# Attention: seven slices of 128 keys for a pair's probabilities, one mix per step, and new orders on the engines

### What does this kernel compute?

```python
# 4 x 12 heads, 448 positions, head size 64
q_n, k_n = (rmsnorm(q, g_q), rmsnorm(k, g_k))
scores = 1.0 / np.sqrt(64) * np.matmul(q_n, k_n.transpose(0, 1, 3, 2))
attn = np.exp(scores - np.max(scores, axis=-1, keepdims=True))
attn = attn / (np.sum(attn, axis=-1, keepdims=True) + 1e-09)
x = np.matmul(attn, v)          # rows of 12*64 features
x = _moe_ref(x=x, ...)          # one of 8 experts per row; not touched here
return _moe2_ref(x=x, ...)      # not touched here
```

### Which lines change?

The exponentials of a query tile are written with both heads side by side, 896 keys in a row. They are turned as seven slices of 128 keys (three into one bank, four into the other) in place of eight of 112. The mix has three slices for each head, side by side in TensorE's columns, and one slice that both heads share, against a V tile with zeros off its two blocks. K is loaded in the order of keys that this needs, in pieces of one row, and V by four DMAs a pair. All slices of the mix of a pair stand in the middle of one step. TensorE, VectorE, ScalarE and GpSimd have new orders within a step: among them GpSimd now squares pair n+3 before it takes the roots of pair n+2, and VectorE sums pair n+3 (not n+2) in step n, ahead of the maximum of tile 2. The order of SyncE's loop stays.

```diff
@@ buffers and loads
-        V = sb("V", [P, 2, 2, NT, D])
+        V = sb("V", [128, 2, 2, A_SLICES, D])
+        V_both = sb("V_both", [128, 2, 2 * D])
-        PR = sb("PR", [P, 2, NT, S])
-        PT = sb("PT", [P, 2, 2, NT, S])
+        PR = sb("PR", [P, NT, 2, S])
+        PT = sb("PT", [128, 2, NT, SLICES * P])
...
             def load_qk(it, n):
-                    for i, x in enumerate((q_h, k_h)):
-                        sp.dma_start(raw[:, s, i, :, :], x[heads_of(it, n), :, :].rearrange("h p x -> p h x"))\
-                            .then_inc(qk_in[s], 16)
+                    sp.dma_start(raw[:, s, 0, :, :], q_h[heads_of(it, n), :, :].rearrange("h p x -> p h x"))\
+                        .then_inc(qk_in[s], 16)
+                    sp.dma_start(keys_to(s), k_t[:, key_tiles_of(it, n), :]).then_inc(qk_in[s], 16)
...
             def load_v(it, n):
                     if there(it, n - 2):
                         sp.wait_ge(mixed, p - 1)
-                    sp.dma_start(V[:, s, :, :, :].rearrange("p h t d -> p h (t d)"),
-                                 v_h[heads_of(it, n), :, :].rearrange("h p x -> p h x")).then_inc(v_in[s], 16)
+                    for h in range(2):
+                        v_head = v_h[head_of(it, n, h), :, :].squeeze(0)
+                        own = v_head[h * SHARED:h * SHARED + A_SLICES * 128, :]
+                        shared = v_head[S - SHARED:S, :] if h == 0 else v_head[0:SHARED, :]
+                        sp.dma_start(V[:, s, h, :, :], own.rearrange("(a r) d -> r a d", r=128)).then_inc(v_in[s], 16)
+                        sp.dma_start(V_both[h * D:(h + 1) * D, s, h * D:(h + 1) * D], shared).then_inc(v_in[s], 16)
...
             for n in range(-2, PAIRS):
                 load_v(0, n + 1)
                 load_qk(0, n + 4)
                 write_x(n - 2)
@@ GpSimd's step (roots is the first half of what over_rms was)
             def step(it, n):
-                x_squares(it, n - 3)
-                if n != -2:
+                if isinstance(it, int) and n == -1:
+                    roots(it, 1)
+                    over_rms(it, 1)
+                    squares(it, 2)
+                elif n != -2:
+                    squares(it, n + 3)
+                    roots(it, n + 2)
+                    x_squares(it, n - 3)
                     over_rms(it, n + 2)
-                    squares(it, n + 3)
                 weight_quarters(it, n)
@@ VectorE's step
+                pair_squares(it, n - 4)
+                over_den(it, n - 1)
                 row_max(it, n, 0)
+                low(it, n + 1, 0, QL, QH, q_lo, q_hi)
                 row_max(it, n, 1)
-                low(it, n + 1, 0, QL, QH, q_lo, q_hi)
+                if isinstance(it, int) and n == 1:
+                    sums(it, 3, 0)
+                    sums(it, 3, 1)
+                if n > -1:
+                    sums(it, n + 3, 0)
+                    sums(it, n + 3, 1)
+                row_max(it, n, 2)
                 b_copy(it, n - 1, 3)
-                if n > -1:
-                    sums(it, n + 2, 0)
-                    sums(it, n + 2, 1)
                 low(it, n + 1, 1, KL, KH, k_lo, k_hi)
-                row_max(it, n, 2)
                 x_rows_out(it, n - 2)
                 row_max(it, n, 3)
+                b_copy(it, n, 1)
                 logits(it, n - 2)
-                b_copy(it, n, 1)
-                over_den(it, n - 1)
-                pair_squares(it, n - 3)
@@ ScalarE's step
+                b_copy(it, n - 1, 2)
                 a_copy(it, n - 1, 2)
-                b_copy(it, n - 1, 2)
                 high(it, n + 1, 0, QH, q_hi, q_turned)
                 exp(it, n, 0)
+                exp(it, n, 1)
+                out_T(it, n - 2)
                 a_copy(it, n - 1, 3)
-                exp(it, n, 1)
                 high(it, n + 1, 1, KH, k_hi, k_turned)
-                out_T(it, n - 2)
@@ TensorE: transposes of the probabilities, mix, step
-                for i in range(NT):
-                    cols = slice(i * P, (i + 1) * P)
-                    last = nc.tensor.transpose(tpa[0:P, cols], PR[:, 0, j, cols], c.ident[0:P, 0:P])
+                probs = PR[:, j, :, :].rearrange("p h s -> p (h s)")
+                for i in range(A_SLICES):
+                    last = nc.tensor.transpose(tpa[:, i * P:(i + 1) * P], probs[:, i * 128:(i + 1) * 128], c.ident[0:P, 0:P])
...
-                for h in range(2):
-                    last = nc.tensor.matmul(mix_bank(it, n)[h * D:(h + 1) * D, 0:S], V[:, s, h, i, :],
-                                            PT[:, s, h, :, i * P:(i + 1) * P], start=(i == 0), stop=(i == NT - 1))
+                if i < A_SLICES:
+                    for h in range(2):
+                        at = (h * (A_SLICES + 1) + i) * P
+                        nc.tensor.matmul(bank[h * D:(h + 1) * D, 0:S], V[:, s, h, i, :], PT[:, s, :, at:at + P],
+                                         start=(i == 0), stop=False)
+                else:
+                    nc.tensor.matmul(bank[:, 0:S], V_both[:, s, :], PT[:, s, :, SPLIT_AT:SPLIT_AT + P],
+                                     start=False, stop=True).then_inc(mixed, 1)
...
             def step(it, n):
-                scores(it, n, 0)
-                scores(it, n, 1)
-                turn_probs(it, n - 1, 2)
-                turn(it, n + 1, 0)
-                turn_probs(it, n - 1, 3)
-                mix(it, n - 2, 2)
-                mix(it, n - 2, 3)
-                    turn(it, n + 1, 1)
-                turn_probs(it, n, 0)
-                scores(it, n, 2)
-                scores(it, n, 3)
-                turn_rows(it, n - 2)
-                route(it, n - 2)
-                turn_probs(it, n, 1)
-                mix(it, n - 1, 0)
-                mix(it, n - 1, 1)
+                turn_probs(it, n - 1, 2)
+                turn(it, n + 1, 0)
+                scores(it, n, 0)
+                scores(it, n, 1)
+                for i in range(A_SLICES):
+                    mix(it, n - 2, i)
+                scores(it, n, 2)
+                mix(it, n - 2, A_SLICES)
+                turn_probs(it, n - 1, 3)
+                turn(it, n + 1, 1)
+                turn_rows(it, n - 2)
+                turn_probs(it, n, 0)
+                scores(it, n, 3)
+                turn_probs(it, n, 1)
+                route(it, n - 2)
```

More of the change, by code:

```diff
@@ L61 @@
 HT = PART // 2
+SLICES = 2 * S // 128
+A_SLICES = SLICES // 2
+SPLIT_AT = A_SLICES * P
+SHARED = S - A_SLICES * 128
 SLOTS2 = 36
@@ L207, in attention @@
     q_h = q.rearrange("b h (p t) d -> (b h) p (t d)", t=NT)
-    k_h = k.rearrange("b h (p t) d -> (b h) p (t d)", t=NT)
-    v_h = v.rearrange("b h (p t) d -> (b h) p (t d)", t=NT)
+    k_t = k.rearrange("b h (t p) d -> p (b h t) d", t=NT)
+    v_h = v.rearrange("b h s d -> (b h) s d")
     with ExitStack() as ctx:
@@ L348, in heads_of, with head_of, key_tiles_of, keys_to @@
             return bass.ds(4 * it + 2 * n, 2)
+        def head_of(it, n, h):
+            return bass.ds(4 * it + 2 * n + h, 1)
+        def key_tiles_of(it, n):
+            return bass.ds(2 * NT * (2 * it + n), 2 * NT)
+        def keys_to(s):
+            return raw[:, s, 1, :, :].rearrange("p h (t d) -> p (h t) d", d=D)
         block = ctx.enter_context(nc.Block())
@@ L409, in weight_corners @@
                         load_corners(sp, (step + 1) % GROUPS, w_l2, c.raw0, c.raw0_in)
+            sp.wait_ge(fixed, 6)
             for n in range(-2, PAIRS):
@@ L441, in squares, with roots @@
                         nc.gpsimd.tensor_tensor(sq[:, s, i, :], x, x, ALU.mult).then_inc(squared, 1)
-            def over_rms(it, n):
+            def roots(it, n):
                 if there(it, n):
@@ L455, in over_rms @@
                         pool.wait_ge(pool_step, 2 * p - 2)
+            def over_rms(it, n):
+                if there(it, n):
+                    p, s = 2 * it + n, n % 2
                     if there(it, n - 2):
@@ L556, in _ @@
             nc.vector.memset(quarter_eps[:, :], 0.25 * D * 1e-6).then_inc(fixed, 1)
+            nc.vector.memset(V_both[:, :, :], 0.0).then_inc(fixed, 1)
             def row_max(it, n, j):
@@ L581, in b_copy @@
                     dve.wait_ge(b_turned, 4 * p + j + 1)
-                    nc.vector.tensor_copy(PT[:, n % 2, 1, j, :], tpb[0:P, 0:S]).then_inc(b_out_dve, 1)
+                    nc.vector.tensor_copy(PT[:, n % 2, j, SPLIT_AT:], tpb[:, 0:S]).then_inc(b_out_dve, 1)
             def x_rows_out(it, n):
@@ L650, in step @@
                     return
+                pair_squares(it, n - 4)
+                over_den(it, n - 1)
                 row_max(it, n, 0)
+                low(it, n + 1, 0, QL, QH, q_lo, q_hi)
                 row_max(it, n, 1)
-                low(it, n + 1, 0, QL, QH, q_lo, q_hi)
+                if isinstance(it, int) and n == 1:
[5 more added lines that the diff above has]
+                row_max(it, n, 2)
                 b_copy(it, n - 1, 3)
-                if n > -1:
```

(81 more changed lines are left out.)

### What does the profiler show before the change?

How to read it: one execution, slowest core, us unless ns; L and a number is a source line. 1 busy time by engine, 2 the same in 40 slices (tenths; PEclk the granted TensorE clock), 3 DMA queues, 4 the chain that set the end, 5 groups by cost and what they waited for, 6 DMA issues and landing times. The chain is left out here.

```text
span 1124.8 us, 22115 instructions
## 1 busy us (share of the span) xinstructions
PE 1100.3 (98%) x7392; PEld 974.9 (87%) x7393; DVE 767.9 (68%) x1409; ACT 608.6 (54%) x1445; POOL 360.1 (32%) x361
## 2 busy tenths in 40 slices
PE   8999999999889999999999999999999999999997
PEld 7666666666589999999999899999999999999997
DVE  7788888888785655565557875575579674673762
ACT  6878788787755655565555752341344443441430
POOL 6988888887420011011105103010012002000002
PEclk9999999999999999999999999999999999999999
DMA  4466645553266776787677341331331334332312
GB/s 128 117 187 172 186 140 170 161 142 103 70 159 190 196 192 182 195 213 191 173 197 184 89 143 44 113 105 51 108 103 43 113 105 147 112 101 56 108 36 98
DMA packets 207780, 149.66 MB, mean 133 GB/s; under 512 B 12446, under 2 KB 203550, under 8 KB 207718
## 3 DMA queue, kind: packets, MB, share of 16 engines
q1 hardware_dynamic: 203910, 133.80, 43.0%
q0 software_dynamic: 3568, 14.82, 4.3%
q10 hardware_dynamic: 240, 0.23, 0.1%
HBM read 128.29 MB, written 20.53 MB: 132 GB/s over the span
## 5 line engine op out<-in xcount | busy, mean ns | idle before, releaser
L2171 PE MATMUL qb<-BH,l_WH 128*128 128x448 f32 x504 | 185.4, 368 | 0.6 <-DVE quads L1980 0.6
L2173 PE MATMUL qb<-BH,l_WL 128*128 128x448 f32 x504 | 185.3, 368 | 0.0
L2172 PE MATMUL qb<-BL,l_WH 128*128 128x448 f32 x504 | 185.3, 368 | 0.0
L1876 ACT ACTIVATE l_WH<-stream 128x384 fp32r<-128x384 f32 x209 | 100.7, 515 | 127.0 <-PE ob L2194 102.4
L2112 POOL TENSOR_TENSOR quads<-quads 128x448 f32<-128x448 f32 x24 | 30.6, 1277 | 381.2 <-DVE quads L1980 381.2
L1980 DVE TENSOR_TENSOR quads<-qb,quads 128x448 f32<-128x448 f32 x168 | 100.1, 620 | 67.1 <-PE qb L2173 66.6
L1976 DVE TENSOR_TENSOR l_WL<-stream,l_WH 128x384 fp32r<-128x384 f32 x209 | 121.6, 600 | 20.4 <-ACT l_WH L1876 20.3
L854 ACT ACTIVATE PR<-sc,negmax 112x448 f32<-112x448 f32 x192 | 121.1, 645 | 14.0 <-DVE negmax L563 12.6
L1710 PE MATMUL hb<-XH,W1H 128*128 128x256 f32 (+1 forms) x384 | 110.9, 289 | 4.6 <-DVE W1L L1589 3.9
L1710 PE MATMUL yb<-HH,W2H 128*128 128x256 f32 (+1 forms) x384 | 112.9, 294 | 0.4 <-DVE W2L L1650 0.4
L2192 PE MATMUL ob<-l_WH,GH 128*128 128x384 f32 x336 | 112.5, 335 | 0.4 <-DVE Y L2060 0.4
(11 more groups left out here) (277 smaller groups left out, 2536.3 us busy)
## 6 DMA issues: line engine op xcount, KB each, us to landing
raw<-in_moe_w_dram SPq DMA_DIRECT2D x68, 384.0 KB, 4.6
stream<-in_moe_w_dram SPq DMA_DIRECT2D x48, 512.0 KB, 5.2
stream<-w_sums SPq DMA_DIRECT2D x92, 192.0 KB, 2.4
w_sums<-Sb SPq DMA_DIRECT2D x12, 768.0 KB, 6.5
stream<-in_moe_w_out_dram SPq DMA_DIRECT2D x48, 192.0 KB, 2.4
stream<-in_moe_w_val_dram SPq DMA_DIRECT2D x36, 192.0 KB, 2.8
stream<-in_moe_w_gate_dram SPq DMA_DIRECT2D x33, 192.0 KB, 2.6
raw<-in_q_dram SPq DMA_DIRECT2D x24, 224.0 KB, 3.3
```

Of the source, the lines that this page charges most:

```text
L2171: nc.tensor.matmul(bank, wh, bh, start=(k == 0), stop=False)
L2172: nc.tensor.matmul(bank, wh, bl, start=False, stop=False)
L2173: mm = nc.tensor.matmul(bank, wl, bh, start=False, stop=(k == 2))
```

### How fast was the old version?

| what | before |
|---|---|
| time, median of 3 runs (lowest to highest) | 1122.66 us (1122.17 to 1123.46) |
| span of the profiled execution (its time is among the three runs') | 1124.8 us |
| span 180 to 220 us: PE / PEld / DVE / ACT / POOL busy | 40.00 / 27.59 / 33.05 / 32.35 / 36.18 us of 40 |
| granted TensorE clock in that stretch (1.00 is 2.4 GHz) | 1.00 |
| two score tiles on PE, from the first weight load to the next group's | 185.75 to 187.17 us |
| four 128x112 transposes of q on PE, to the next group | 187.98 to 188.40 us |

### What happened to the run time?

Slower: a run takes 23.0% more time than it did.

| what | before | after |
|---|---|---|
| time, median of 4 runs (lowest to highest) | 1122.68 us (1122.17 to 1123.46) | 1379.85 us (1377.11 to 1382.12) |
| ratio, 95% interval | | 1.2295 (1.228 to 1.231) |
| span of the profiled execution | 1124.8 us | 1380.6 us |
| a step of the attention | 11.72 us | 24.47 us (19 steps, 47.60 to 512.48 us) |
| granted TensorE clock in the steps | 1.00 (60 to 260 us) | 0.70 (80 to 480 us) |

The kernel is 257 us slower. The profiled execution before, at 1124.8 us, is somewhat longer than the timed runs: in all other kernels here the span is 1.5 us less than the time of the same run. The page after, part 2: busy tenths in 40 slices, and the granted clock.

What follows compares the result with a forecast made beforehand. TensorE was taken to bound the attention at 11.72 us a step; a round of 20.6 us plus 0.7 for the clock, 21.3, less 11.72 is 9.6 us over 19 steps, 182 us, giving 1305 us, between 1255 and 1370.

Steps and rivals of the forecast that it cites:

- What bounds it: Attention: TensorE is busy through each 11.72 us step; the change saves one transpose in eight, some 0.4 us a step.
- the way to the other side: Attention loads run far enough ahead that no loop closes; 0.4 us kept over 24 steps, 1113 us; chance of faster 0.04.
- The round through the load: Attention steps 2 to 20: every step holds a full round from mix through load to next mix, 20.6 us.
- The terms at full clock: In each attention round: load after the mix 6.5 us, GpSimd 8.3, TensorE's turn, scores and mix 5.8; 20.6 in all.
- The clock: TensorE in the attention: its clock may fall after the pauses, allowed 0.7 us a step.
- My own figure for transposes at half clock on the round: Attention with TensorE's transposes at half clock on the loop: some 24 us a step, 1356 us in all.

### Why was the prediction right in its direction and short in its size?

**What bounds it.** That TensorE's stream sets the 11.72 us step, and that the shorter transposes save it some 0.4 us, is shown for single steps: wherever nothing else held a step, it took 11.3 us. Kept over all steps, as the way to the other side had it (the loads run ahead and the 0.4 us are kept 24 times, 1113 us), this is not: with both orders put back the mean step is 11.59 us, as in every second step TensorE waits 0.5 us for GpSimd's scaling.

**The round through the load.** That q and k are issued only behind the mix, while their squares and sums had been moved ahead of work of the same step, so that each step holds mix, load, squares, root, scaling, turn, scores and mix: right, and the main cause of the slowdown. With q and k issued ahead of V the kernel took 1210.1 us, with squares and sums put back 1152.5 us, with both 1126.1 us, against 1379.9 us for the change and 1122 us before. The excess is 257 us, and these two orders account for 254 of it. The smaller pieces, the four V loads, the 128-key slices, the shared slice of the mix and all other orders were in the kernel of 1126.1 us too: together, what they save against what they cost, they leave 3.9 us of loss.

**The terms at full clock.** I gave 6.5 us for the load behind the mix, 8.3 for GpSimd and 5.8 for TensorE, 20.6 in all. In the trace after, k landed 6.3 us behind the mix (316.49 to 322.83) and GpSimd took 8.5 (to 331.29). With TensorE kept at work through its pauses, turn to mix took 6.1 us (298.03 to 304.17), and the step 21.09 us. Each term was right within 0.3 us, and their sum within 0.5.

**The clock: this step failed.** I allowed 0.7 us a step for the clock after the pauses, and gave no working for it. It costs 3.4: with 78 transposes that nothing needs put into each pause the granted clock was 1.00 and the step 21.09 us, without them 24.47. Over 19 steps the clock is 51 us of the 75 by which 1305 us was short, and the 0.5 us of the terms at full clock are 9; without the 51 us the time would have stayed inside my range, which ended at 1370 us. My own figure for transposes at half clock on the round, 24 us a step, was near the mark, and I priced it as the far end instead of the likeliest case. The trace has TensorE at 0.50 for 9.9 us, from 327.1 to 337.0, over the turn and the scores up to the mix. The half clock also shifts the round: the scaling is done at 331.29, but the turn starts only at 333.57, behind transposes and routing at half clock, so the way that binds goes by the sums, the maximum and the copy on VectorE. I had named the sums and the maximum and priced none of the three.

The Trainium skill, on the page "TensorE: Matmul & The Clock Gate", section "HAM oscillation — how this bites in real kernels", describes loops whose every round starts at half clock again because TensorE waits for a DMA in between. The trace agrees: the clock is 0.50 after each of the 18 pauses of 8.8 to 9.3 us between 80 and 500 us, though here TensorE waits for the load by way of GpSimd and VectorE.

**The opening, not in the sum.** Pair 0 is mixed 9 us later than before (V issue at 47.60 against 38.74). With the 60 us of the steps, that leaves about 6 us, and the traces have them behind the attention's loads: from the last V issue to the end of the span it is 845.7 us after (534.95 to 1380.6) and 839.7 before (285.06 to 1124.8). The granted clock is below 1.00 there from 560 to 610 us (0.93 and 0.86 in two stretches of 25 us), before in one such stretch (0.93 from 310 to 335 us). What makes these 6 us is open.

**What I had not seen.** A second round: a raw buffer is freed by the scaling, and the next load into it must be squared before the following scaling. With q and k issued ahead of V it made every second step 19.3 us long: in one of them k landed 7.4 us after its issue, behind the weight traffic issued just ahead of it. The change itself hides this round behind the longer one.

### What carries over to other kernels?

Before an operation is moved ahead within a step, follow its data back to the load, with the semaphores and the order of the issuing queue, and add up the whole round; a load that was a step ahead becomes a term of every step. If the round leaves TensorE pauses, price its stream at half clock unless a trace shows that it stays up. Where buffers are few, each frees the next load: undoing one round may only uncover another, so test the parts of the cure alone and together.

### What did the runs show of the hardware that was not expected?

- After an 8.9 us pause the half clock lasted 9.9 us of steady work (PE busy 9.83 us of them), and a longer pause did not mean a longer half clock. In the kernel with q and k issued ahead of V it was over about 3.7 us after a pause of 6.3 us (204.04 to 207.69, from the lengths of its matmuls), and some 10 us after one of 3.6 us (232.24 to about 242).
- Short pauses cost clock too, and not always. In the kernel with squares and sums put back, a pause of 2.1 us was followed by 3.2 us at 0.50 (216.87 to 220.08) in the steps of 15.1 us and more, and by none in those of 13.3 to 13.6 us.
- With 78 transposes of the identity in each 9 us pause (8.7 us of work) the clock stayed at 1.00.
- K in pieces of 256 bytes landed no later than in pieces of 1 KB. The row is of the kernel after (80 to 480 us), where the queues carried 79 GB/s; before it took 3.8 us (180 to 260 us, 140 GB/s). The two are not alike in all else: before, the V load was issued 0.9 us ahead of k, and after, the V loads were issued 1.2 to 2.8 us ahead of it.

```profile
raw<-in_k_dram SPq DMA_DIRECT2D x16, 224.0 KB, 3.3
```

The Trainium skill, on the page "DMA: Bandwidth & Descriptors", section "Specifications", sets 512 bytes as the least transfer for line rate. The time to landing of this load shows no loss, but the engines' time does: with K and V in pieces of 256 bytes, in the kernel of 1126.1 us, the same 133.80 MB on queue q1 took 44.6% of the 16 engines' span of 1125.2 us, against 43.0% of 1124.8 us before, which is some 18 us more.
